# Fused attention and mixer kernel: x low part a group later, key tiles and block sums made on chip

## What was changed

- x_l of a group is made one slot after its x_h (slot i-5's in slot i), and the values product has two banks in turn, 3 and 7, where it had one. The ring of the dense products has two banks during attention, and its fills begin at slot 17 and end at 28.
- Keys come once (384 KB a pair, not 720 KB); the window tiles are copied out of them on chip, by ScalarE for pair 0 and GpSimd for the others. The pads are zeroed by GpSimd.
- The transposed values are not loaded, and VectorE's sums of them are gone. "vs" is now 12 products of the value windows with a selector asel, "vp" one product with a second selector psel that puts the blocks in their rows. A DMA spreads the result to the 12 tiles, where GpSimd copied it.
- VectorE copies two of three pT tiles out of PSUM, ScalarE one, where it was the reverse.
- In the slots before 17 without a "vs", TensorE makes four transposes whose result nobody reads. Twenty, where there were 16, stand ahead of the first slot.
- In a slot the dense products now stand ahead of the transposes of P. The weight parts that GpSimd splits are spread one to a slot from slot 3.

```diff
-    WARM = 16
-    SLOTS = NG + 4
+    QB = 3 * BLOCK // 16
+    WARM, KEEP = 20, 4
+    SLOTS = NG + 5
...
-            [("qT", [128, 2, S], fp32), ("P", [128, NP_, GT, KA], fp32), ("pT", [KA, 2, GT * 128], fp32),
-             ("vT", [128, 2, S], fp32), ("mask", [128, 3, KA], fp32)],
+            [("qT", [128, 2, S], fp32), ("kT", [128, 2, S + 2 * WINDOW], fp32), ("P", [128, NP_, GT, KA], fp32), ("pT", [KA, 2, GT * 128], fp32),
+             ("mask", [128, 3, KA], fp32), ("asel", [KW, 3, 32], fp32), ("psel", [128, 4, QB], fp32)],
...
-        SC, PTB, OT = bank[4:6], bank[6], bank[7]
+        SC, PTB, OT = bank[4:6], bank[6], [bank[3], bank[7]]
...
 
         fills_at = {i: [] for i in range(SLOTS)}
         for p in range(NP):
-            fills_at[max(1, GP * p)].append(("vs", p))
+            fills_at[max(0, GP * p - 1)].append(("vs", p))
+            fills_at[max(1, GP * p)].append(("vp", p))
         b0 = [("v", 0, m) for m in range(SC6)] + [("u", 0, f, n) for f in range(FC) for n in range(2)]
-        for n, i in enumerate((16, 17, 18, 19, 20, 21, 22, 23, 24, 24, 25, 25, 26, 27)):
+        for n, i in enumerate((17, 18, 19, 20, 21, 22, 23, 24, 24, 25, 25, 26, 27, 28)):
             fills_at[i].append(b0[n])
...
-            return n % 4 if n < ATT else (4 + n - ATT) % 8
+            return n % 2 if n < ATT else (2 + n - ATT) % 8
 
         def pT_count(n):
 
-            return (pT_dve, n // GP + 1) if n % GP == 0 else (pT_act, n // GP * (GP - 1) + n % GP)
...
@@ -232,24 +237,33 @@
             else:
                 eng.wait_ge(s5_step, G + 1 - G // GC)
 
+        def windows(p):
+
+            row = kT[:, p % 2, :]
+            return bass.AP(row.tensor, row.offset, [row.ap[0], [TQ, NT], [1, KW]])
...
             def load_k(p):
                 if p >= 2:
-                    sp.wait_ge(qk_done, GP * (p - 1))
-                sp.dma_start(kw[:, p % 2, :, :], kw_in[p]).then_inc(k_in[p % 2], 16)
+                    sp.wait_ge(ks_ready, p - 1)
+                    sp.wait_ge(*((win_act, 1) if p == 2 else (win_pool, p - 2)))
+                sp.dma_start(kT[:, p % 2, WINDOW:WINDOW + S], kT_in[p]).then_inc(k_in[p % 2], 16)
 
             def load_q(p):
                 if p >= 2:
                     sp.wait_ge(qk_done, GP * (p - 1))
                 sp.dma_start(qT[:, p % 2, :], qT_in[p]).then_inc(q_in[p % 2], 16)
 
-            def load_vT(p):
-                if p >= 2:
-                    sp.wait_ge(vb_ready, p - 1)
-                sp.dma_start(vT[:, p % 2, :], vT_in[p]).then_inc(vT_at[p % 2], 16)
+            def load_sums(p):
+
+                sp.wait_ge(vsum_ready, p + 1)
+                if p >= NVB:
+                    sp.wait_ge(pv_done, GP * (p - NVB + 1))
+                sp.dma_start(vw[KW:KA, p % NVB, :, :],
+                             vsum[KW:KA, p % 2, :].unsqueeze(1).to_broadcast([NB, NT, 2 * D])).then_inc(vw_ready[p % 2], 16)
 
             def load_v(p):
                 if p >= NVB:
@@ -270,25 +284,24 @@
...
             load_k(0)
-            load_vT(0)
+            load_q(0)
+            load_v(0)
             load_k(1)
             load_q(1)
+            load_v(1)
+            load_sums(0)
             load_item(0)
-            load_v(0)
-            load_vT(1)
-            load_item(1)
-            load_v(1)
-            load_item(2)
-            sp.dma_start(cw[:, :], cw_in2).then_inc(cw_in, 16)
-            n = NST
+            n = 1
             for p in range(2, NP):
-                load_vT(p)
                 load_k(p)
                 load_q(p)
                 load_v(p)
+                load_sums(p - 1)
                 if n < 6:
                     load_item(n)
                     n += 1
+            load_sums(NP - 1)
+            sp.dma_start(cw[:, :], cw_in2).then_inc(cw_in, 16)
...
+            g.memset(kT[:, :, 0:WINDOW], 0.0).then_inc(kpads, 1)
+            g.memset(kT[:, :, WINDOW + S:S + 2 * WINDOW], 0.0).then_inc(kpads, 1)
...
-            def spread_sums(p):
-
-                pool.wait_ge(vsum_ready, p + 1)
-                pool.wait_ge(kw_ready, p + 2 if p == 0 else min(p + 1, NP))
-                if p >= NVB:
-                    pool.wait_ge(pv_done, GP * (p - NVB + 1))
-                if n_hi:
-                    pool.wait_ge(split_hi, n_hi)
-                src = vsum[KW:KA, p % 2, :].unsqueeze(1).to_broadcast([NB, NT, 2 * D])
-                g.tensor_copy(vw[KW:KA, p % NVB, :, :], src).then_inc(vw_ready, 1)
-                pool.wait_ge(vw_ready, p + 1)
+            def spread_windows(p):
+
+                pool.wait_ge(k_in[p % 2], 16 * (p // 2 + 1))
+                if p >= 2:
+                    pool.wait_ge(qk_done, GP * (p - 1))
+                g.tensor_copy(kw[:, p % 2, :, 0:KW], windows(p)).then_inc(win_pool, 1)
...
             parts = [(x, part) for x in items[:KC + KC // 2] for part in range(3)]
             spread_keys(0)
+
...
             for i in range(1, NG + 1):
                 n = i - 1
                 pool.wait_ge(rinv_ready, n + 1)
                 pi = P[:, n % NP_, :, :]
                 g.tensor_tensor(out=pi, in0=pi, in1=rinv[:, n * GT:(n + 1) * GT].unsqueeze(2).to_broadcast([128, GT, KA]),
                                 op=ALU.mult).then_inc(norm_done, 1)
+                if i % GP == 1 and i // GP + 1 < NP:
+                    spread_windows(i // GP + 1)
                 if i % GP == 2 and i // GP + 1 < NP:
                     spread_keys(i // GP + 1)
-                p = i // GP if i > 2 else 0
-                if i == 2 or i > 2 and i % GP == 1 and p < NP:
-                    pool.wait_ge(norm_done, i)
-                    spread_sums(p)
-                if i >= 2:
-                    for _ in range((2, 0, 1)[i % GP]):
-                        if parts:
-                            split_part(*parts.pop(0))
+                for _ in range(0 if i < 3 else 1 if i < 17 else 2):
+                    if parts:
+                        split_part(*parts.pop(0))
...
-            act.dma_start(qT[:, 0, :], qT_in[0]).then_inc(q_in[0], 16)
             act.wait_ge(eps_ready, 1)
             a.activation(warm[:, :], eps[:, :], ACT.Exp)
+            act.wait_ge(k_in[0], 16)
+            act.wait_ge(kpads, 2)
+            a.activation(kw[:, 0, :, 0:KW], windows(0), ACT.Copy).then_inc(win_act, 1)
...
             def take(u):
                 src = out_of_ring(u)
                 if u[0] == "vs":
+                    a.activation(vs_s[:, u[1] % 2, :], src[:, 0:2 * D], ACT.Copy).then_inc(vs_ready, 1)
+                elif u[0] == "vp":
                     p = u[1]
                     if p >= 2:
-                        act.wait_ge(vw_ready, p - 1)
-                    a.activation(vsum[KW:KA, p % 2, :], src[KW:KA, 0:2 * D], ACT.Copy,
-                                 scale=1.0 / BLOCK).then_inc(vsum_ready, 1)
+                        act.wait_ge(vw_ready[p % 2], 16 * (p // 2))
+                    a.activation(vsum[KW:KA, p % 2, :], src[KW:KA, 0:2 * D], ACT.Copy).then_inc(vsum_ready, 1)
...
-                if i >= 4:
+                if 4 <= i < NG + 4:
                     n = i - 4
                     p, r = divmod(n, GP)
                     act.wait_ge(pv_done, n + 1)
                     c0 = r * GT * TQ
-                    a.activation(x_h[p // PPB][:, p % PPB, c0:c0 + GT * TQ], OT[:, 0:GT * TQ], ACT.Copy).then_inc(xh_ready, 1)
-                if 3 <= i < NG + 3 and (i - 3) % GP > 0:
+                    a.activation(x_h[p // PPB][:, p % PPB, c0:c0 + GT * TQ], OT[n % 2][:, 0:GT * TQ],
+                                 ACT.Copy).then_inc(xh_ready, 1)
+                if 3 <= i < NG + 3 and (i - 3) % GP == 1:
...
+                if i % GP == 1 and i // GP + 1 < NP:
+                    key_maxima(i // GP + 1)
+                if i >= 5:
+                    n = i - 5
                     p, r = divmod(n, GP)
                     b, c0 = p // PPB, r * GT * TQ
                     dve.wait_ge(xh_ready, n + 1)
-                    vv.tensor_tensor(out=x_l[b][:, p % PPB, c0:c0 + GT * TQ], in0=OT[:, 0:GT * TQ],
+                    vv.tensor_tensor(out=x_l[b][:, p % PPB, c0:c0 + GT * TQ], in0=OT[n % 2][:, 0:GT * TQ],
                                      in1=x_h[b][:, p % PPB, c0:c0 + GT * TQ].bitcast(fp32),
                                      op=ALU.subtract).then_inc(xl_ready, 1)
                 if 1 <= i <= NG:
@@ -584,10 +604,6 @@
                     vv.tensor_scalar(rinv[:, cols], rsum[:, cols], 1e-9, None, ALU.add).then_inc(den_ready, 1)
                     dve.wait_ge(den_ready, i)
                     vv.reciprocal(rinv[:, cols], rinv[:, cols]).then_inc(rinv_ready, 1)
-                if i % GP == 1 and i // GP + 1 < NP:
-                    key_maxima(i // GP + 1)
-                if i % GP == 2 and i // GP + 1 < NP:
-                    value_sums(i // GP + 1)
                 if i < NG:
                     dve.wait_ge(qk_done, i + 1)
                     if i >= NP_:
@@ -601,8 +617,6 @@
```

(109 more changed lines are left out.)

## The computation

```python
a = reference of attention, per batch and head (B=2, H=8, S=768, D=64):
k_sum = k.reshape(B, H, S // 32, 32, D).max(axis=3)
v_sum = v.reshape(B, H, S // 32, 32, D).mean(axis=3)
scores_l = scale * q @ k.T, kept where abs(i - j) < 16, else -1e9
scores_s = scale * q @ k_sum.T + log(32)
a = softmax(concat([scores_l, scores_s], axis=-1))
x = a @ concat([v, v_sum])                    # heads side by side: (2, 768, 512)

h = maximum(x @ w_in, 0.0)                    # 512 -> 1024
u, v = h[..., :512], h[..., 512:]
v_n = (v - mean(v)) / sqrt(var(v) + 1e-6)     # over the last axis
gated = u * (einsum('ts,bsd->btd', w_spatial, v_n) + b_spatial[None, :, None])
x = gated @ w_out                             # 512 -> 512

h = maximum(x @ w_in2, 0.0)                   # 512 -> 1024
c = conv of 3 taps along the sequence, per channel
out = (h * sigmoid(c)) @ w_out2               # 1024 -> 512
```

## The kernel as it stood

| | |
|---|---|
| median of 3 runs (lowest to highest) | 367.46 us (366.86 to 370.37) |
| profiled execution: time; span | 368.71 us; 366.9 us |
| TensorE busy (matmul; weight load) | 338.2 us, 92%; 295.8 us, 81% |
| VectorE, ScalarE, GpSimd busy | 213.1, 127.0, 115.5 us |
| mean granted clock of TensorE | 0.94 |
| granted clock in 10-30, 30-40, 40-70, from 70 us | 0.50, 0.84, 0.67, 0.99 to 1.00 |
| TensorE busy in 10 us slices from 0 to 70 us | 4.61, 6.48, 7.38, 6.65, 7.42, 8.31, 7.29 us |

### One profiled run, no edit

The page is one execution under the profiler, slowest core; times in us unless marked ns, Lnnn a source line. Parts: engine busy times, 40 slices in busy tenths (PEclk is TensorE's granted clock), DMA queues, the critical chain, the costliest instruction groups (busy, mean ns, idle before and its releaser), DMA issues.

```text
span 366.9 us, 5885 instructions
## 1 busy us (share of the span) xinstructions
PE 338.2 (92%) x2288; PEld 295.8 (81%) x2288; DVE 213.1 (58%) x498; ACT 127.0 (35%) x364; POOL 115.5 (31%) x116
## 2 busy tenths in 40 slices
PE   4577685998998999999999999999999999999996
PEld 4355464676788889988999999999999888889984
DVE  1757576445330599235444697588855667756662
ACT  1555756655652414334211112422312213221111
POOL 3477767654230699960000591000000000000000
PEclk9557858699999999999999999999999999999999
DMA  7996885464000121015400010000000003000004
GB/s 307 324 330 207 277 277 166 125 217 145 2 3 0 45 100 43 2 41 185 119 0 2 4 54 2 1 2 0 0 2 0 0 2 145 27 2 0 2 1 172
DMA packets 9275, 30.53 MB, mean 83 GB/s; under 512 B 1184, under 2 KB 1184, under 8 KB 9248
## 3 DMA queue, kind: packets, MB, share of 16 engines
q1 hardware_dynamic: 9104, 29.77, 24.1%
q10 hardware_dynamic: 144, 0.39, 0.3%
HBM read 27.01 MB, written 3.15 MB: 82 GB/s over the span
## 4 chain that ended last, share of the span: by engine, by line
PE 79%; ACT 8%; DMA 5%; DVE 4%; issue 3%; POOL 0%; DVEq 0%; POOLq 0%
PE bank L756 25%; PE bank L758 25%; PE bank L757 24%; ACT P L470 6%; DMA kw<-in_kw 4%; PE bank L748 2%; PE bank L735 2%; ACT pT L465 1%; DVE P L601 1%; DVE x_l L577 1%; ACT x_h L459 1%; PE bank L725 1%; DVE rinv L584 1%; DMA out<-obuf 1%; DVE ks L541 1%
## 5 line engine op out<-in xcount | busy, mean ns | idle before, releaser
L470 ACT ACTIVATE P<-P,nmax 128x120 f32<-128x120 f32 x96 | 36.7, 383 | 38.7 <-DVE nmax L601 38.7
L758 PE MATMUL bank<-g_h,W_l 128*128 128x384 f32 x128 | 43.0, 336 | 0.0
L757 PE MATMUL bank<-g_l,W_h 128*128 128x384 f32 x128 | 42.9, 335 | 0.0
L756 PE MATMUL bank<-g_h,W_h 128*128 128x384 f32 x128 | 42.9, 335 | 0.0
L577 DVE TENSOR_TENSOR x_l<-bank,x_h 128x256 fp32r<-128x256 f32 x24 | 10.2, 425 | 52.1 <-ACT x_h L459 52.1
L757 PE MATMUL bank<-wo_l,hg_h 128*128 128x512 f32 x96 | 38.0, 396 | 0.0
L758 PE MATMUL bank<-wo_h,hg_l 128*128 128x512 f32 x96 | 38.0, 396 | 0.0
L756 PE MATMUL bank<-wo_h,hg_h 128*128 128x512 f32 x96 | 37.9, 395 | 0.0
L383 POOL TENSOR_TENSOR P<-P,rinv 128x480 f32<-128x480 f32 x24 | 23.7, 987 | 42.0 <-DVE rinv L586 42.0
L758 PE MATMUL bank<-wsT_h,vn_l 128*128 128x384 f32 x96 | 32.1, 334 | 0.0
L756 PE MATMUL bank<-wsT_h,vn_h 128*128 128x384 f32 x96 | 32.1, 334 | 0.0
(11 more groups left out here) (96 smaller groups left out, 778.0 us busy)
## 6 DMA issues: line engine op xcount, KB each, us to landing
kw<-in_kw SPq DMA_DIRECT2D x8, 720.0 KB, 4.3
vw<-in_vw SPq DMA_DIRECT2D x8, 576.0 KB, 5.3
vT<-in_vT SPq DMA_DIRECT2D x8, 384.0 KB, 6.4
out<-obuf SPq DMA_DIRECT2D x12, 256.0 KB, 2.1
qT<-in_q SPq DMA_DIRECT2D x7, 384.0 KB, 5.1
stage<-in_wsT SPq DMA_DIRECT2D x6, 384.0 KB, 2.8
stage<-in_w_in SPq DMA_DIRECT2D x4, 512.0 KB, 10.8
stage<-in_w SPq DMA_DIRECT2D x4, 512.0 KB, 4.9
```

The source lines that it names most:

```text
L470: a.activation(P[:, i % NP_, j, :], P[:, i % NP_, j, :], ACT.Exp, bias=nmax[:, c:c + 1], scale=-1.0, accum_out=rsum[:, c:c + 1]).then_inc( ...
L756: t_.matmul(dst, lhs[0](c), rhs[0](c), start=first, stop=False)
L757: t_.matmul(dst, lhs[0](c), rhs[1](c), start=False, stop=False)
L758: ins = t_.matmul(dst, lhs[1](c), rhs[0](c), start=False, stop=last)
```

## On the chip

Run time went down by 3.2%.

| | before | after |
|---|---|---|
| median (lowest to highest) | 367.21 us (366.86 to 370.37, 4 runs) | 356.12 us (354.97 to 357.62, 4 runs) |
| span of the profiled execution | 366.9 us | 354.6 us |
| mean granted clock | 0.94 | 0.995 |

The ratio is 0.9682, with a 95% interval of 0.9617 to 0.9747: 11.1 us faster in the medians, and 12.3 us between the two profiled spans.

What follows compares the result with a forecast made beforehand. It took a ScalarE-VectorE ring to bound the early attention groups and TensorE those from group 16; savings of 8.5, 4 and 1.5 us, less 2.9, came to about -11, so 356.5 us, range 351 to 362.

Steps and rivals of the forecast that it cites:

- four terms: Groups from 25.0 to 65.6 us save 8.5, start saves 4, later dense products give back 2.9, TensorE-bound groups save 1.5.
- The ring bounds the groups, and x_l leaves it.: In the 24 attention groups before dense products, a ring through ScalarE and VectorE is the limit; without x_h and x_l, about 2.6 us.
- 8.7 us for three groups, so 8.5 us saved from slot 4 to slot 15.: Over the 11 groups from 25.0 to 65.6 us, a pair of heads takes 8.7 us against 11.2, saving about 8.5.
- Ring and engine sums near each other, with no more between them.: Ring left at about 2.6 us a group; sums per pair near that: VectorE 7.7, ScalarE 7.1, GpSimd about 8 us.
- The start: slot 4 at about 21 us for 25.: Before group 4, held by the third pair's key tiles: smaller loads and no transposed values start it near 21, saving 4 us.
- One slot later gives back 2.9 us.: Where dense products begin: they start one group later, which costs 2.9 us.
- The stretch with dense products: 1.5 us saved.: TensorE-bound groups: fills cover the pT copy, about 0.35 us each over some 10 groups, less 2 for selector products.
- After that nothing changes.: After 125 us the kernel's time stays the same.
- The risk that TensorE stays at the 1.2 GHz level and becomes the limit at over 4 us a slot.: First 60 us: clock stays 0.5, idle transposes and selector products make TensorE the limit; about 371 us; slower given 0.02.

## Afterwards

### Why the prediction was right in its sum, and where it was not

**The main cause.** Two of the change's parts carry the whole gain of 11.1 us. The first takes x_l off a ring: VectorE made it in the slot in which ScalarE made x_h behind the exponentials, so VectorE's queue stood 3.9 us in three groups (one pair of heads, 11.2 us), and with it the next group's maxima, for which the exponentials wait. Putting x_l a slot later in the kernel before, with two banks for values and nothing else, took it from 367.26 to 361.70 us; taking that alone back out of the kernel after made it 362.14, of which the profiles put 3.6 us on the slots with x_l and 2.1 us on a later start. The second puts the dense products ahead of the transposes of P in TensorE's queue, so that the copy of pT runs behind 2.9 us of products. Undone alone it cost 3.5 us (359.63), 2.9 of them placed by the trace, and added to the first in the kernel before it took 361.70 to 356.32. The kernel before with just these two parts takes 356.32 us, the whole change 356.12.

**The sum.** The prediction was 356.5 us, and 356.12 was measured. That closeness is in part luck: of its four terms the largest was 4.5 us too large, and the other three together 5.8 us too small (1.7 at the start, 1.1 for the later slot, 3.0 in the stretch with dense products), and they cancelled. (The four measured terms add up to 12.3 us, the difference of the two profiled executions; that of the medians is 11.1.)

- *The ring bounds the groups, and x_l leaves it.* Right. The list of waits has no wait of x_l for x_h after the change, and a slot takes 3.11 us where it took 3.77.
- *8.7 us for three groups, so 8.5 us saved from slot 4 to slot 15.* The pace of the groups was nearly right, the saving was not: it was 4.0. (At 8.7 for three, eleven groups against the 40.6 us of before give 8.7 rather than 8.5.) Where no load was waited for, three groups took 8.86 us (28.00 to 36.86) and 9.07 (46.89 to 55.96). At 8.86 the eleven slots would take 32.5 us and save 8.1, an estimate; they took 36.6. The step that failed is that this term let no load hold up these slots, and two did. TensorE stood before slot 6 for the third pair's values, asked for at 14.82 us and landed at 23.73: slots 4 and 5 took 8.66 us together, where they took 6.61 before. The selector products read the windowed values, and so put that load in TensorE's queue four slots earlier than the values product needs it. In slot 10 VectorE stood 2.1 us for the fifth pair's keys: SyncE's queue first waited for block sums, which ScalarE wrote at 30.25 us, so the keys were asked for at 31.79 and landed at 39.80, and the three groups around them took 10.03. With the third pair's values asked for earlier the first wait went (slot 6 2.90 us after slot 5), but the second pair's values then landed later, and the kernel took 355.63 us, no clear gain.
- *Ring and engine sums near each other, with no more between them.* Slots without a load still differ, from 2.3 to 3.6 us. In the long ones the copy of pT stands ahead of the reciprocals: 0.69 us on VectorE, after four transposes (0.64), after ScalarE's copy (0.50), after x_h and the exponentials. It is the smaller part of the miss, 0.2 to 0.4 us in three groups.
- *The start: slot 4 at about 21 us for 25.* It started at 19.34, so 5.7 us for 4; in three other kernels with the same first loads (idle transposes left out; transposes of P ahead of the products; x_l put back) it started at 19.25, 21.23 and 21.46. The estimate lies within that spread. (It read the third pair's keys as landed at 24.16 us; the load's row, 14.68 and 9.42, gives 24.10.) But the lead does not reach the end. The kernel before, with its large loads and the two parts above, starts slot 4 at 23.69, slot 15 at 58.85 and the dense products at 60.38; the kernel after is at 19.34, 55.96 and 61.78. So 1.5 us of the lead went into the waits for loads, and the rest and 1.4 us more into the slot by which the dense products start later.
- *One slot later gives back 2.9 us.* It was 1.8.
- *The stretch with dense products: 1.5 us saved.* The mechanism was right and the size was off: 4.5. TensorE's idle time there was 3.52 us and is none now, as estimated (0.35 a group). The selector products were booked at 2 us, but the products for block sums that they replace had cost 0.8 there, so they added 1.2. And one group's scores and values (1.3 us) are done ahead of the stretch now, and the transposes take 5.4 us where they took 6.3, which the estimate did not count.
- *After that nothing changes.* Right: 242.41 and 242.49 us.
- *The risk that TensorE stays at the 1.2 GHz level and becomes the limit at over 4 us a slot.* It did not come. The granted clock was 1.00 in all but one slice of 10 us. In the kernel before, x_l a slot later alone already brought the clock up (0.88 at 30 to 40 us and 1.00 at 40 to 50 us, with no idle transposes). The Trainium skill, "TensorE: Matmul & The Clock Gate", section "HAM oscillation — how this bites in real kernels", says that waits between bursts of matmuls bring the clock down again, and names a change of the loop's structure as a remedy. The traces agree in so far as the clock rose once the waits of the ring were shorter. But the clock was not where the gain was: without the idle transposes it was 0.83 to 1.00 from 10 us to 60 and the kernel took 355.21 us, and with x_l put back it was 1.00 from 40 us on and slots 10 to 15 still took 3.42 us each.

x_l held up the reciprocals and maxima behind it in VectorE's queue. On TensorE, after dense products, the first weight load of the transposes of P starts at 69.30 us, while the last product runs and 0.23 us ahead of the first transpose; four transposes then take 0.44 us on the chain. After a wait the weight load starts 0.03 us ahead, and they take 0.62 us. The Trainium skill, "TensorE: Matmul & The Clock Gate", section "Architectural detail: the array is 16× 32×32, not 1× 128×128", states that ScalarE's and VectorE's queues are strictly first in, first out, while TensorE can pull a weight load ahead of matmuls that are running. The traces agree with both; that the weight load accounts for the whole difference of 0.18 us is not shown.

Not separated: what the smaller key loads, the key tiles made on chip, the selector products and the sums spread by DMA each bring or cost. Their sum, with the idle transposes, the other split of the pT copies and the later slot for dense products, was measured, and it is nil within the spread (356.12 against 356.32). Whether the kernel after would gain from dense products in slot 16 was not tried.

### What to carry to other kernels

In a software pipeline over several in-order queues, look for the instruction that waits in the middle of a queue for another engine's result of the same step; moving it one step later costs a buffer, and here half of 11 us came from that. Where an engine is full, put the long independent work between the instruction that hands a buffer on and the one that waits for it to come back. And before counting what a smaller load brings, follow the lead to the end: it is given back at the next thing that waits, here two loads (one needed earlier by a new instruction, one asked for late behind another wait in SyncE's queue) and work that starts a slot later.

### What the runs showed of the hardware that was not expected

- The granted clock followed the work by itself: with x_l a slot later as the only change it went 0.50, 0.67, 0.88, 1.00 over the slices from 10 to 50 us, where the kernel before had 0.50, 0.50, 0.84, 0.67. Without the idle transposes the kernel after had 0.83, 0.83, 1.00, 0.90, 0.93 over the slices from 10 to 60 us, with them 1.00, 0.83, 1.00, 1.00, 1.00, and was no faster for it. At 0.50 the clock does show: in the kernel before with x_l later and the products ahead of the transposes, transposes, values and scores stood on the chain at 1.08, 1.05 and 1.05 us from 46.26 us, and those three groups took 10.01 us, where with x_l later alone and a clock of 1.00 there three such groups took 9.36.
- The selector products, which write four groups of 32 rows, are cheap: 12 products of 128 columns took 0.79 us at full clock and 1.51 us at the 1.2 GHz level. Four transposes of 128 columns took 0.62 us at full clock after a wait.
- With the same first loads, the second slot started at 9.49, 9.86, 11.69 or 11.77 us in different runs. In the late ones the first values landed 1.1 to 2.0 us later, and the products that had waited for them ran at or near the 1.2 GHz level (selector products 1.33 and 1.51 us, against 0.79).
